# Two batches in turn: the order of chunks, loads and weight splits in a retention and two-layer FFN kernel

## The edit

Even chunks now belong to batch 0 and odd ones to batch 1, so that a chunk's state comes from the chunk but one before; a tile of 512 tokens holds 256 of either batch, and each row of a store goes out in two pieces of 256 tokens. Chunks 0 and 1 start from no state, chunks 10 and 11 leave none. The loads at the start are put in another order, the scores of chunk 1 come behind the read-out of chunk 0, and there are 4 and 2 fill products instead of 6 and 4. VectorE splits weight slot 0 behind chunk 3's state instead of ahead of chunk 4's, and masks the scores of chunk 5 ahead of the split of slot 2. The buffer of aged states is doubled.

```diff
 WARM_UP = 6
-FILL = (6, 4)
+FILL = (4, 2)
 FIRST = TB // C
+SHARE = TB // B
 CHUNKS = B * NC
...
             sb("gap", [P, 5616 + 2 * PAIRS * D - PAIRS * C], at=att)
-            aged = sb("aged", [P, PAIRS, D], at=att)
+            aged = [sb(f"aged{i}", [P, PAIRS, D], at=att) for i in range(2)]
         forms = [(sb(f"form_hi{i}", [P, HALF, TB], F32R), sb(f"form_lo{i}", [P, HALF, TB], F32R))
...
         def scores(g):
-            banks = ((2, 5) if g == 1 else (0, 1)) if g < EARLY else (4, 7)
+            banks = (0, 1) if g < EARLY else (4, 7)
             return [psum[:, n, :] for n in banks]
...
         def pair_by_pair(g):
-            return g < EARLY and g != 1
+            return g < EARLY
...
         def updates(g):
-            return g // NC * (NC - 1) + min(g % NC + 1, NC - 1)
+            return min(g + 1, CHUNKS - B)
         def states(g):
-            return g // NC * (NC - 1) + g % NC
+            return g - B + 1
         def aged_states(g):
-            return g // NC * (NC - 2) + min(g % NC, NC - 2)
+            return g - B + 1
+        def in_tile(g):
+            n = g % B * (SHARE // C) + g // B % (SHARE // C)
+            return slice(n * C, (n + 1) * C)
+        def opens(g):
+            return g < B
+        def closes(g):
+            return g >= CHUNKS - B
             def load_qk(g):
...
                     sp.wait_ge(scores_done, 2 * (g - 2 + 1))
-                    if (g - 2) % NC:
+                    if not opens(g - 2):
                         sp.wait_ge(q_dec_ready, states(g - 2))
...
                     cols = slice(n * HW, (n + 1) * HW)
-                    sp.dma_start(source(g)[0][:, cols], qk_in[g // NC, g % NC, :, cols]).then_inc(landed(g, n)[0], 16)
+                    sp.dma_start(source(g)[0][:, cols], qk_in[g % B, g // B, :, cols]).then_inc(landed(g, n)[0], 16)
             def load_kv(g):
...
                     sp.wait_ge(y_done, g - 2 + 1)
-                cols = slice(0 if g % NC < NC - 1 else HW, 2 * HW)
-                sp.dma_start(source(g)[1][:, cols], kv_in[g // NC, g % NC, :, cols]).then_inc(landed(g, 2)[0], 16)
+                cols = slice(HW if closes(g) else 0, 2 * HW)
+                sp.dma_start(source(g)[1][:, cols], kv_in[g % B, g // B, :, cols]).then_inc(landed(g, 2)[0], 16)
             def store(tile):
...
                     sp.wait_ge(acc_free, KC * (NTB + tile) + d + 1)
-                    sp.dma_start(out[d, :, tile * TB:(tile + 1) * TB], (raw_c if tile == 2 else raw_b)[:, d, :]
-                                 ).then_inc(stored, 16)
+                    to = out[d, :, :].rearrange("p (b s) -> p b s", b=B)[:, :, tile * SHARE:(tile + 1) * SHARE]
+                    x = (raw_c if tile == 2 else raw_b)[:, d, :].rearrange("p (b s) -> p b s", b=B)
+                    sp.dma_start(to, x).then_inc(stored, 16)
             load_qk(0)
-            load_qk(1)
             load_table(T_MASK, T_WIDTH, mask_landed)
             load_kv(0)
+            load_qk(1)
+            load_kv(1)
             load_table(T_QDEC, T_MASK, q_decay_landed)
-            load_kv(1)
             load_qk(2)
...
             def decay_k(g):
-                if g % NC < NC - 1:
+                if not closes(g):
+                    if g == B:
+                        pool.wait_ge(update_done, updates(0))
                     pool.wait_ge(*landed(g, 2))
...
             def decay_q(g):
-                if g % NC:
+                if not opens(g):
                     pool.wait_ge(*landed(g, 0))
...
             for g in range(CHUNKS):
-                c = g % NC
                 if g >= 2:
...
                     pool.wait_ge(mask_landed, 16)
-                if g == 1:
+                if g == B:
                     pool.wait_ge(q_decay_landed, 16)
...
                 decay_k(g)
-                if 0 < c < NC - 1:
+                if not opens(g) and not closes(g):
                     pool.wait_ge(state_ready, states(g))
-                    pool.tensor_tensor(aged[:, :, :], state[g % 2][:, :, :], s_decay.to_broadcast([P, PAIRS, D]),
+                    pool.tensor_tensor(aged[g % 2][:, :, :], state[g % 2][:, :, :], s_decay.to_broadcast([P, PAIRS, D]),
                                        ALU.mult).then_inc(aged_ready, 1)
...
             def round_x(g):
                 act.wait_ge(y_done, g + 1)
-                tokens = slice(g % FIRST * C, (g % FIRST + 1) * C)
+                tokens = in_tile(g)
                 to = by_row((x_hi, raw_b, raw_c)[g // FIRST][:, :, tokens])
...
             def cross_q(g):
-                if g % NC == 0 or g >= CHUNKS:
+                if opens(g) or g >= CHUNKS:
                     return
...
             def mask_scores(g):
-                if g >= 1:
+                if g >= 2:
                     dve.wait_ge(y_done, g - 1 if g < EARLY else g)
...
             def renew_state(g):
-                if g % NC == NC - 1:
+                if closes(g):
                     return
                 dve.wait_ge(update_done, updates(g))
-                new = state[(g + 1) % 2][:, :, :]
+                new = state[g % 2][:, :, :]
                 upd = update(g).rearrange("p (a d) -> p a d", a=PAIRS)
-                if g % NC:
+                if not opens(g):
                     dve.wait_ge(aged_ready, aged_states(g))
-                    dve.tensor_tensor(new, upd, aged[:, :, :], ALU.add).then_inc(state_ready, 1)
+                    dve.tensor_tensor(new, upd, aged[g % 2][:, :, :], ALU.add).then_inc(state_ready, 1)
                 else:
...
             def rest_of_x(g):
-                tokens = slice(g * C, (g + 1) * C)
+                tokens = in_tile(g)
                 dve.wait_ge(x_hi_ready, g + 1)
             def chunk_of_sums(g):
...
                 n = g - 2 * FIRST
-                tokens = slice(n * C, (n + 1) * C)
+                tokens = in_tile(g)
                 c = y(g)
-            dve.memset(state[0][:, :, :], 0.0).then_inc(zeroed, 1)
+            dve.memset(state[1][:, :, :], 0.0).then_inc(zeroed, 1)
             dve.memset(one[:, :], 1.0).then_inc(consts_ready, 1)
...
             dve.wait_ge(zeroed, 1)
-            mask_scores(0)
-            mask_scores(1)
             for g in range(EARLY):
-                if g > 1:
-                    mask_scores(g)
+                mask_scores(g)
                 if g:
                     rest_of_x(g - 1)
-                if g == FIRST:
+                renew_state(g)
+                if g == FIRST - 1:
                     split_in_lo(0, 0)
                     split_lo(0, 0)
-                renew_state(g)
             split_in_lo(0, 1)
...
             step(0, 0)
+            mask_scores(EARLY)
             split_lo(0, 2)
-            mask_scores(EARLY)
             step(0, 1)
             def score(g):
...
                 pe.wait_ge(*landed(g, 0))
-                if g == 2:
-                    pe.wait_ge(probs_ready, 2)
-                if g > 2:
+                if g:
                     pe.wait_ge(probs_ready, 2 * g)
...
             def renew(g):
-                if g % NC == NC - 1:
+                if closes(g):
                     return
...
                     pe.wait_ge(probs_ready, 2 * (g + 1))
-                elif g % NC:
-                    pe.wait_ge(state_ready, states(g))
-                else:
-                    pe.wait_ge(probs_ready, 4)
+                elif g:
+                    pe.wait_ge(state_ready, updates(g - 1))
...
                     pe.wait_ge(acted, unit(0, 1) + 1)
-                if g % NC:
+                if not opens(g):
                     pe.wait_ge(q_cross_ready, states(g))
...
                                            v_rows(g)[:, h * D:(h + 1) * D], probs(g)[:, at:at + C],
-                                           start=(g % NC == 0 and b == 0), stop=True, skip_group_check=True)
+                                           start=(opens(g) and b == 0), stop=True, skip_group_check=True)
                 mm.then_inc(y_done, 1)
...
             score(0)
-            score(1)
             keep_busy(FILL[0])
...
             renew(0)
+            score(1)
             keep_busy(FILL[1])
-            for g in range(1, EARLY):
-                if g > 1:
-                    score(g)
+            renew(1)
+            read_out(1)
+            for g in range(B, EARLY):
+                score(g)
                 read_state(g)
...
```

More of the change, by code:

```diff
@@ L1013, in _ @@
             pe.wait_ge(zeroed, 1)
-            zeros = state[0][:, 0:2, :].rearrange("p a d -> p (a d)")
+            zeros = state[1][:, 0:2, :].rearrange("p a d -> p (a d)")
             def keep_busy(count):
```

## The computation

```python
for t in range(S):
    state = gamma * state + k[:, :, t] (outer) v[:, :, t]      # gamma = 1 - 2**(-5 - head)
    y[:, :, t] = scale * q[:, :, t] @ state
x = y.transpose(0, 2, 1, 3).reshape(B * S, H * D)              # 1536 x 512
h = x @ moe_w_in;  g = maximum(h, 0) + log1p(exp(-abs(h)));    x = g @ moe_w_out
h = x @ moe2_w_in; g = h * clip(h + 3, 0, 6) / 6;              return g @ moe2_w_out
```

## The kernel as it stood

| | |
|---|---|
| times, us | 556.06 (555.72 to 557.18) |
| profiled execution, us | 557.2 |
| its span, us | 555.4 |
| granted TensorE clock, mean | 0.996 |
| PE busy | 547.7 us, 99% |
| VectorE, ScalarE, GpSimd busy | 71%, 50%, 32% |
| first dense product starts | 27.00 us |
| first of 40 slices: PE busy, clock, DMA | 7 tenths, 8 tenths, 303 GB/s |

### Its profile

One profiled execution on the slowest core, in us unless ns is written; L12 is line 12 of the kernel. 1 busy time (PEld: TensorE's weight loads), 2 busy tenths in 40 slices (PEclk: granted clock), 3 DMA queues, 4 the chain that ended last, 5 costly groups with the idle time before them and its releaser, 6 DMA issues.

```text
span 555.4 us, 7888 instructions
## 1 busy us (share of the span) xinstructions
PE 547.7 (99%) x2944; PEld 450.9 (81%) x2944; DVE 393.5 (71%) x604; ACT 276.4 (50%) x455; POOL 180.2 (32%) x208
## 2 busy tenths in 40 slices
PE   7999999999999999999999999999999999999997
PEld 6777777888888888888888888888888888888886
DVE  2666576788887777777657576778778888877653
ACT  1564454776878777767213432544444434334211
POOL 2722310007666665510000000007667776610000
PEclk8999999999999999999999999999999999999999
DMA  8666542232221122222233323232224112221522
GB/s 303 266 222 196 189 138 73 77 114 73 80 76 60 56 74 77 77 77 56 96 113 114 114 77 113 77 114 70 82 77 147 52 68 77 76 78 46 182 76 77
DMA packets 24902, 58.46 MB, mean 105 GB/s; under 512 B 2080, under 2 KB 2080, under 8 KB 24864
## 3 DMA queue, kind: packets, MB, share of 16 engines
q1 hardware_dynamic: 24864, 57.95, 32.0%
HBM read 54.79 MB, written 3.15 MB: 104 GB/s over the span
## 4 chain that ended last, share of the span: by engine, by line
PE 97%; DMA 1%; DVE 0%; issue 0%; SPq 0%; ACT 0%; DVEq 0%
PE psum L955 31%; PE psum L956 30%; PE psum L957 30%; PE psum L896 2%; PE psum L949 2%; DMA qk_lead<-qk_in 1%; PE psum L936 1%; PE psum L916 1%; PE psum L1018 1%; SPq L341 0%; DVE probs_lead L681 0%; DVE w_in L656 0%; DVE x_lo L705 0%; ACT g_c L589 0%; DVEq L679 0%
## 5 line engine op out<-in xcount | busy, mean ns | idle before, releaser
L955 PE MATMUL psum<-g_hi,w_out 128*128 128x512 f32 x384 | 150.2, 391 | 0.0
L956 PE MATMUL psum<-g_lo,w_out 128*128 128x512 f32 x384 | 149.5, 389 | 0.0
L957 PE MATMUL psum<-g_hi,w_out 128*128 128x512 f32 x384 | 149.4, 389 | 0.0
L788 DVE TENSOR_TENSOR sums_h<-psum,sums_h 128x512 f32<-128x512 f32 x96 | 64.5, 686 | 44.4 <-PE psum L957 44.4
L453 POOL TENSOR_TENSOR sums<-stage 128x256 f32<-128x256 f32 x16 | 15.4, 960 | 240.7 <-DMA stage<-weights_in 240.7
L955 PE MATMUL psum<-form_hi,w_in 128*128 128x512 f32 x224 | 87.1, 389 | 0.0
L956 PE MATMUL psum<-form_lo,w_in 128*128 128x512 f32 x224 | 87.1, 389 | 0.0
L957 PE MATMUL psum<-form_hi,w_in 128*128 128x512 f32 x224 | 87.1, 389 | 0.0
L955 PEld LDWEIGHTS psum<-g_hi,w_out 128*128 128x128 f32 x384 | 72.1, 188 | 16.0 <-issue 1.2
L957 PEld LDWEIGHTS psum<-g_hi,w_out 128*128 128x128 f32 x384 | 72.1, 188 | 14.9
L956 PEld LDWEIGHTS psum<-g_lo,w_out 128*128 128x128 f32 x384 | 72.1, 188 | 14.7
(11 more groups left out here) (99 smaller groups left out, 783.6 us busy)
## 6 DMA issues: line engine op xcount, KB each, us to landing
stage<-weights_in SPq DMA_DIRECT2D x80, 512.0 KB, 3.8
qk<-qk_in SPq DMA_DIRECT2D x16, 256.0 KB, 3.6
kv<-kv_in SPq DMA_DIRECT2D x6, 512.0 KB, 4.0
qk_lead<-qk_in SPq DMA_DIRECT2D x8, 256.0 KB, 6.8
kv_lead<-kv_in SPq DMA_DIRECT2D x4, 512.0 KB, 8.4
out_t<-raw_b SPq DMA_DIRECT2D x8, 256.0 KB, 4.6
out_t<-g_c SPq DMA_DIRECT2D x4, 256.0 KB, 2.1
table<-table_in SPq DMA_DIRECT2D x1, 518.0 KB, 6.4
```

What stands on the lines that cost most here:

```text
L788: dve.tensor_tensor(to, a, b, op).then_inc(combined, 1)
L955: pe.matmul(to, w[0], x[0], start=start, stop=False)
L956: pe.matmul(to, w[0], x[1], start=False, stop=False)
L957: return pe.matmul(to, w[1], x[0], start=False, stop=stop)
```

## Forecast, written ahead of the run

TensorE, busy 99% of the span, was taken to bound the kernel, with loads and fill pacing the head. Terms -1.7 - 0.6 - 0.25 + 0.2 gave about -2.4 us: 553.7 us, range 551.6 to 555.8.

## Measured

The edit hardly moved the run time (+0.29%).

The changed kernel took 557.87 us (median of 8 runs, 556.16 to 558.61), the kernel before beside it 555.89 us (8 runs, 555.56 to 557.43). The ratio is 1.0029, 95% interval 1.0017 to 1.0041: slower by some 1.6 us. The forecast was 553.7 us. The profiled execution took 557.75 us.

The account below looks back on a forecast made before the run.

Parts of the forecast that it names:

- The head, forecast 2.55 us shorter: Start of the kernel: 1.7 us from chunk 2, 0.6 from the weight split wait and 0.25 from the gap at 36.80.
- TensorE's work stays: Whole kernel: ten chunks still read a state and ten renew one, so only head and tail can change the time.
- From there chunks follow as before: From chunk 2's start, forecast at about 14.9 us, later chunks were to keep their old pace and the 1.7 us lead.
- The gain of 1.7 us: Head: chunk 2's scores were to start at about 14.9 us instead of 16.66, 1.7 us earlier.
- the 1.6 us for 512 KB at 303 GB/s: Head loads: chunk 0's k and v were to land 1.6 us after the mask, itself due at about 7.7 us.
- The wait for the first weight split: Head: TensorE's 0.61 us wait for VectorE's split of the first weight slot was to go, the split coming a chunk earlier.
- The gap ahead of chunk 5's read-out: At 36.80 us: earlier loading of weight slot 2 was to remove half of a 0.50 us gap, 0.25 us.
- The store's shorter rows: Tail: the last store, 2.1 us to landing, gets shorter pieces, forecast to add 0.2 us.
- The route to slower that the forecast named: Head: four fill products fewer idle TensorE before its clock rises, costing some 8 us, about 562 us; slower had chance 0.09.

## Afterwards

### Why the prediction was wrong

The prediction was 2.4 us faster; the kernel became 0.29% slower (interval 0.17% to 0.41%), some 1.6 us. Profiled executions of both kernels and of variants of them show 0.8 us of this. The main cause is at the end: the last four stores write rows of 1 KB instead of 2 KB, which makes the time from the start of the last evictions to the end 5.8 us instead of 5.15, 0.64 us more. Nearly as much, 0.62 us, comes from TensorE's work that moved from the head into the middle of the kernel. The head, forecast 2.55 us shorter, was 0.46 us shorter in the mean and paid for neither. With whole rows put back in all stores the changed kernel stood at 0.9992 of the kernel before (0.9976 to 1.0009), with whole rows in the last four alone at 0.9996 (0.9980 to 1.0013), and in both traces the tail was 5.1 us again.

- **"TensorE's work stays" was right in sum and wrong in place. This is the first of two steps that failed.** The forecast counted an earlier start of chunk 2 as gain. Part of that start is earlier only because chunk 1, now the first of its batch, reads no state; that read, 0.60 us of TensorE, comes back at chunk 6, which used to open batch 1. Chunk 5 likewise gets an update of 0.61 us, and chunk 10 loses one. From chunk 5's read-out to the last evictions TensorE hardly idles, so 0.6 us of work added there is 0.6 us of time: that stretch took 512.96 to 512.98 us in three traces with the old order of chunks and 513.57 to 513.61 us in five with the new one. All of the difference is there by chunk 11's read-out of its state, 53.44 us after chunk 5's in the kernel before and 54.08 us in the changed one.
- **"From there chunks follow as before" did not hold. This is the second step that failed, and the larger one.** Chunk 2 was forecast to start at 14.9 us and started at 14.34, 14.37, 14.61 and 15.83 us in four traces of the changed order with 4 and 2 fill products, so that place was right (the 1.6 us for 512 KB at 303 GB/s on the way is 1.7, which changes little). The gain of 1.7 us was too large because it was counted from one execution of the kernel before, a late one: 16.59 us, against 15.40 with its stores in pieces and 16.36 with less fill. In the mean chunk 2 came 1.33 us earlier, of which 0.60 is the dropped read. From there the forecast had another 0.6 us less up to the first dense product and 0.25 us less up to chunk 5's read-out; the means are 0.35 and 0.52 us more. The stretch from chunk 2 to the first dense product took 10.41 us in all three traces with the old order and 10.41, 10.78, 10.80 and 11.05 us with the new one.
- **The wait for the first weight split went, and others took its place.** The 0.6 us wait ahead of the first dense product is gone. Chunk 4 waits instead: 0.47 us for its decayed k in two traces, one of them the profiled execution of the changed kernel, where k and v landed 12.8 us after their issue instead of 11.3; 0.56 us for its probabilities in the two traces with whole rows at the end, since VectorE's splits now stand ahead of chunk 4's mask and one of them took 1.53 us instead of 0.68. The forecast left out that the loads do not come earlier with TensorE: chunk 4's k and v had landed at 21.4, 21.4 and 21.9 us with the old order and at 21.5, 21.5, 22.6 and 23.2 us with the new one, with the DMA engines over 90% busy in nearly every slice from 10 to 22 us in both.
- **The gap ahead of chunk 5's read-out did not shrink.** An earlier load of weight slot 2 was to halve it, and that load was issued at 23.8 us instead of 27.5. The gap was 0.24, 0.50 and 1.10 us in the three traces with the old order and is 0.50, 0.91, 0.91 and 0.92 us in the four of the changed order with 4 and 2 fill products. Masking chunk 5's scores ahead of the split of slot 2 only swaps two pieces of the same VectorE chain; the step behind both, the second activation, still ends last: in all eight traces the read-out starts 0.10 or 0.11 us after it.
- **The store's shorter rows were sized at 0.2 us and cost 0.64.** Each of the four issues takes 0.19 us longer (345 to 537 ns), and each store lands 2.6 us after its issue instead of 2.1. In the kernel before, pieces in the stores alone made the tail 5.79 us.
- **The route to slower that the forecast named was not the one taken.** It priced a low clock behind less fill at some 8 us. In the profiled execution of the changed kernel the first scores, the fill and the first read-out did run at low speed (2.08, 2.07 and 1.97 us); chunk 2 started 1.5 us later there than in a trace with all of them at full speed (15.83 and 14.37 us), and chunk 5's read-out 0.4 us later (36.58 and 36.14). With 4 and 2 fill products in place of 6 and 4 the kernel before took 0.9986 of its time (0.9972 to 1.0000), and with the old fill the changed kernel stood at 1.0009 (0.9995 to 1.0023), beside 1.0012 (0.9995 to 1.0030) with the new one. That excludes 8 us; an effect of less fill on the changed kernel of up to about 1 us is not excluded.

The sum in the traces: -0.46 us up to chunk 5's read-out (mean of four traces against mean of three, whose ranges overlap), +0.62 in the middle, +0.64 at the end, +0.8 us together, ratio 1.0014. The second comparison of the two kernels, at another time, gave 1.0012 (0.9995 to 1.0030), with medians 1.3 us apart (557.56 and 556.24 us). The first gave 1.0029; what its further 0.8 us is stays open. The head varies by 1.2 us between executions of the same code (25.81 and 27.00 us to the first dense product), so it may be chance of those runs, but no run shows that.

The Trainium skill's page "DMA: Bandwidth & Descriptors" (section "Specifications") gives 512 B as the least transfer for line rate; by that, pieces of 1 KB would cost nothing. The traces differ: 1.05 MB in pieces of 1 KB kept the DMA engines at about 343 GB/s (mean of the full slices of the DMA view), in rows of 2 KB at about 378.

### What to carry to other kernels

A reordering that keeps the total of work can still move it from a stretch that waits into one that does not; book each moved operation where it lands, not only where it leaves. A layout chosen for the start of a kernel also sets the length of the rows that its last stores write, and those lie bare at the end. An earlier start ahead of loads that still land at their old time can be handed back in waits. Where one trace of a stretch may differ from the next by 1 us, cut several traces at fixed points before crediting a half microsecond to a change.

### What was not expected of the hardware

**Splits on VectorE beside GpSimd.** With the splits moved up, they meet GpSimd's work. VectorE's and then GpSimd's timeline in the changed kernel with its stores written as whole rows:

```profile
21.18 0.68 DVE L671 TENSOR_TENSOR w_in<-stage,w_in 128x512 fp32r<-128x512 f32 x1
21.78 1.53 DVE L679 TENSOR_TENSOR w_out<-stage,w_out 128x512 fp32r<-128x512 f32 x1
```

```profile
21.60 1.17 POOL L453 TENSOR_TENSOR k_dec<-kv,table 128x512 f32<-128x512 f32 x1 [0.60 <-DMA kv<-kv_in]
22.73 1.06 POOL L492 TENSOR_TENSOR aged<-state,table 128x256 f32<-128x256 f32 x1
```

The split that starts beside GpSimd's decay of k ends some 0.5 us after it and takes 1.53 us, more than twice the one ahead of it. In the kernel before, whose GpSimd waits for data while the first slots are split, the first four splits took 0.68 to 0.69 us. The Trainium skill's page "SBUF — State Buffer" (section "SBUF: two separate sides") says that VectorE operations with two SBUF inputs and GpSimd operations that read SBUF take one shared port pair by an exclusive lock; the trace agrees with it so far as the longer split shows.

**TensorE's clock at the start is a matter of the execution.** The granted clock of the kernel before, by stretch (the column ahead of the last two):

```profile
6.00:7.00 1.00, 0.00 (x0) 0.00 (x0) 0.00 (x0) 0.00 (x0) 0.00 (x0) 1.00 0.91 320
...
9.00:10.00 1.00, 1.00 (x8) 0.78 (x5) 0.99 (x2) 0.00 (x0) 0.00 (x0) 0.50 1.02 414
...
12.00:13.00 1.00, 1.00 (x22) 1.00 (x24) 0.00 (x0) 0.29 (x1) 1.00 (x2) 1.00 1.01 408
```

The clock was at 2.4 GHz while TensorE had no work from 6 us on, then granted at half, 1.2 GHz, behind that pause, and back at full by 12 us. In the changed kernel with its stores written as whole rows TensorE waited 2.54 us for the first probabilities, and the granted clock behind that wait was full, 2.4 GHz. A record can also be missing: the trace of the changed kernel shows the clock as full in its first 13 us, while sixteen score products take 2.08 us there and 1.16 us later.

**One DMA engine can hold a whole load back.** In the changed kernel's trace half of the 16 DMA engines had delivered chunk 4's k and v by 20.1 us and the last at 23.2, the last but one at 21.35; before half had delivered by 20.0 us and the last by 21.4 (worked out from each engine's landings in the traces). A load of instructions (16 KB) went by at 17 us in the changed kernel, when the lag grew from 1.5 to 3.0 us; that it is the reason was not tried, and in three of the eight traces such a load went by without the lag growing.
